# Loads without the zero rows between two heads, shorter masks in two parts, first operands copied in halves, and a new order of the list

### What does this kernel compute?

```python
# attention: r, k, v, w are (4, 8, 768, 48), u is (8, 48)
for t in range(S):
    cur = np.einsum('bhd,bhe->bhde', u[None] * k[:, :, t], v[:, :, t])
    y[:, :, t] = np.einsum('bhd,bhde->bhe', r[:, :, t], state + cur)
    state = w[:, :, t][:, :, :, None] * state + np.einsum('bhd,bhe->bhde', k[:, :, t], v[:, :, t])
# x is y as (4, 768, 384)
h = np.maximum(x.transpose(0, 2, 1) @ w_tok1, 0.0) @ w_tok2     # 768 -> 256 -> 768, over the sequence
u = x + h.transpose(0, 2, 1)
x = u + np.maximum(u @ w_ch1, 0.0) @ w_ch2                      # 384 -> 1536 -> 384
gate = sigmoid(causal convolution of x with 5 taps per channel)
out = (gate * (x @ w_val)) @ w_out                              # 384 -> 384
```

### Which lines change?

- r, k and w of all super units but the first come in two DMAs of 48 rows each in place of one of 112 rows. The rows between, which TensorE's 48-row operands do not read but VectorE's and ScalarE's operations pass over, are zeroed once per buffer: four memsets on GpSimd and one on VectorE, all at the start. Each memset covers rows 32 to 63, and the head rows 32 to 47 are loaded after it.
- The masks hold 1,120 columns in place of 1,792 (levels 1 and 32 are read with a repeated index), and come in two DMAs: levels 2, 4, 8 and 1 early, levels 16 and 32 at "q".
- ScalarE's copy of the plain operands of super unit 0 is made in two instructions, r first and then k, and VectorE's two first carries each wait for their own.
- The list is worked over. Of its 43 lines the first three of each side are shown.

```diff
@@ -35,6 +35,7 @@
 QS = SU // CH
 PH = PAIRS * QS
 LEVELS = (1, 2, 4, 8, 16, 32)
+HEAD_ROWS = (slice(0, D), slice(CH, CH + D))
 JOINS = LEVELS[1:] + (CH,)
 RING, ACC = 0, 2
 PAIR_BANK = (4, 6, 2)
@@ -45,6 +46,9 @@
 SLOTS = 2 * QS + 1
 ZEROS = 5
 MASK = PH // 2 * CH // 2
+MASK_COLS = {2: MASK, 4: MASK, 8: MASK, 1: CH, 16: MASK, 32: CH // 2}
+MASK_AT = {m: (sum(list(MASK_COLS.values())[:n]), cols) for n, (m, cols) in enumerate(MASK_COLS.items())}
+EARLY_MASKS, MASKS = MASK_AT[16][0], sum(MASK_COLS.values())
 
 
 def slot(par, p):
@@ -57,43 +61,43 @@
 ORDER = """
-    r:2 F:0 F:1 W:0 L2:0 L1:0 k:2 c:0 c:1 L4:0 W:1 L8:0 d:2 v:0 F:2 L2:1 w:0 L1:1 c:2 r:3 L4:1 L16:0 W:2 c:3 c:4
-    L8:1 L2:2 k:3 L16:1 L32:0 c:5 L4:2 i:0 w:1 L8:2 w:2 L32:1 d:3 T:0 L16:2 v:1 D:0 R:0 c:6 L1:2 w:3 c:7 w:4 T:1 q:0
-    L32:2 D:1 A:0 c:8 F:3 R:1 v:2 B:0 Z:0 w:5 c:9 w:6 w:7 r:4 A:1 T:2 w:8 B:1 Z:1 D:2 R:2 P:0 L1:3 v:3 W:3 w:9 A:2
...
+    F:0 r:2 W:0 F:1 L2:0 c:0 c:1 L1:0 k:2 L4:0 W:1 L8:0 w:0 d:2 v:0 F:2 L2:1 L1:1 c:2 r:3 L4:1 L16:0 W:2 c:3 c:4
+    L8:1 L2:2 k:3 L32:0 c:5 L16:1 c:6 L4:2 i:0 L8:2 w:1 w:2 d:3 L32:1 T:0 L16:2 v:1 D:0 R:0 L1:2 w:3 c:7 w:4 T:1
+    L32:2 D:1 c:8 q:0 A:0 B:0 F:3 R:1 v:2 w:5 Z:0 c:9 w:6 w:7 T:2 r:4 A:1 w:8 B:1 Z:1 D:2 R:2 P:0 L1:3 v:3 W:3 w:9
...
@@ -252,9 +256,8 @@
         st = sb("st", [P, SLOTS, PAIRS, D])
         ut = sb("ut", [P, PAIRS])[:, :]
         ident = sb("ident", [P, P])
-        own_masks = sb("masks", [P, (len(LEVELS) + 1) * MASK], U8)
-        masks = {m: own_masks[:, n * MASK:(n + 1) * MASK] for n, m in enumerate(LEVELS[1:])}
-        mask_pair = own_masks[:, (len(LEVELS) - 1) * MASK:]
+        own_masks = sb("masks", [P, MASKS], U8)
+        masks = {m: own_masks[:, at:at + cols] for m, (at, cols) in MASK_AT.items()}
         ps = ctx.enter_context(nc.psum_tensor("ps", [P, 8, 512], F32))
 
 
@@ -324,12 +327,15 @@
             return wp_sides[home(s)][0:RD, W_AT[m]:W_AT[m] + PH * CH // m]
 
         first_r_in = sem("first_r_in")
+        rk_gaps = [sem(f"rk_gaps{i}") for i in range(4)]
+        w_gaps = [sem(f"w_gaps{i}") for i in range(3)]
         rk_in = [sem(f"rk_in{i}") for i in range(4)]
         decay_in = [sem(f"decay_in{i}") for i in range(3)]
         v_in = [sem(f"v_in{i}") for i in range(2)]
         u_in, cw_in = sem("u_in"), sem("cw_in")
         w_hi, w_lo = sem("w_hi"), sem("w_lo")
         ident_in, mask_in, zero_done = sem("ident_in"), sem("mask_in"), sem("zero_done")
+        late_mask_in = sem("late_mask_in")
         weighed, plain_done = sem("weighed"), sem("plain_done")
         decay_done = {m: sem(f"decay_done{m}") for m in LEVELS[1:] + (CH,)}
         lev_done = {m: sem(f"lev_done{m}") for m in LEVELS}
@@ -384,7 +390,7 @@
 
         def loaded(s):
 
-            return 32 * landings(s) - (16 if landing(s) == landing(0) else 0)
+            return 64 * landings(s) if s else 16
 
         def carried(s, m):
 
@@ -421,15 +427,26 @@
                     sp.wait_ge(ds_done, 4 * (before + 1))
                 for side in sides:
                     cols = slice(side * PH * CH, (side + 1) * PH * CH)
-                    sp.dma_start(rk_sides[at][0:RD, cols], rk[b, i][:, cols])\
-                        .then_inc(first_r_in if (s, side) == (0, 0) else rk_in[at], 16)
+                    to, of, semaphore = rk_sides[at][:, cols], rk[b, i][:, cols], first_r_in if (s, side) == (0, 0) else rk_in[at]
+                    if s == 0:
+                        sp.dma_start(to[0:RD], of).then_inc(semaphore, 16)
+                    else:
+                        sp.wait_ge(rk_gaps[at], 1)
+                        for rows in HEAD_ROWS:
+                            sp.dma_start(to[rows], of[rows]).then_inc(semaphore, 16)
 
             def load_w(s):
 
                 b, i = divmod(s, SUPERS)
                 need(sp, next_done[1], tenant(s) and tenant(s) + 1)
                 need(sp, decay_done[2], tenant(s))
-                sp.dma_start(w_sides[home(s)][0:RD, :], w[b, i]).then_inc(decay_in[home(s)], 16)
+                to, of = w_sides[home(s)], w[b, i]
+                if s == 0:
+                    sp.dma_start(to[0:RD, :], of).then_inc(decay_in[home(s)], 16)
+                else:
+                    sp.wait_ge(w_gaps[home(s)], 1)
+                    for rows in HEAD_ROWS:
+                        sp.dma_start(to[rows, :], of[rows]).then_inc(decay_in[home(s)], 16)
 
             def load_v(s):
 
@@ -468,11 +485,12 @@
                 elif name == "i":
                     sp.dma_start(ident[:, :], ident_d).then_inc(ident_in, 16)
                 elif name == "q":
+                    sp.dma_start(own_masks[:, EARLY_MASKS:], mask_d[:, EARLY_MASKS:]).then_inc(late_mask_in, 16)
                     sp.dma_start(cw[:, :, :].rearrange("p d t -> p (d t)"), conv_d).then_inc(cw_in, 16)
 
             load_w(0)
             load_rk(0)
-            sp.dma_start(own_masks[:, :], mask_d).then_inc(mask_in, 16)
+            sp.dma_start(own_masks[:, 0:EARLY_MASKS], mask_d[:, 0:EARLY_MASKS]).then_inc(mask_in, 16)
             load_rk(1)
             load_w(1)
             products = waited = None
@@ -514,6 +532,10 @@
                         pool.wait_ge(st_decayed, states_until(s, q) - states_until(SUPERS, 0) - s // SUPERS + 1)
                         nc.gpsimd.tensor_tensor(new, new, ds[0:RD, q], ALU.add).then_inc(st_done, 1)
 
+            nc.gpsimd.memset(w_sides[home(1)][CH // 2:CH, :], 0.0).then_inc(w_gaps[home(1)], 1)
+            nc.gpsimd.memset(rk_sides[landing(2)][CH // 2:CH, :], 0.0).then_inc(rk_gaps[landing(2)], 1)
+            nc.gpsimd.memset(w_sides[home(2)][CH // 2:CH, :], 0.0).then_inc(w_gaps[home(2)], 1)
+            nc.gpsimd.memset(rk_sides[landing(3)][CH // 2:CH, :], 0.0).then_inc(rk_gaps[landing(3)], 1)
             for kind, n, name in PROGRAM:
                 if kind == "att" and name == "D" and n >= SUPERS:
                     states(n)
@@ -528,10 +550,17 @@
                 act.wait_ge(w_in[n], 16)
                 copy(wt[name][:, HI, c0:c0 + cols], raw(n)).then_inc(w_hi, 1)
 
+            def first_operands_of_side(n):
+
+                side, (at, semaphore) = first_rk[home(0)], ((1, first_r_in), (PH * CH, rk_in[landing(0)]))[n]
+                act.wait_ge(semaphore, 16)
+                plain, first = rk_sides[landing(0)][0:RD, at:at + 1], side[0:RD, at:at + 1]
+                steps = [[2, PH * CH // 2], [1, 1]]
+                copy(bass.AP(first.tensor, first.offset, [list(first.ap[0])] + steps),
+                     bass.AP(plain.tensor, plain.offset, [list(plain.ap[0])] + steps)).then_inc(plain_done, 1)
+
             def first_operands(s):
 
-                if s == 0:
-                    act.wait_ge(first_r_in, 16)
                 act.wait_ge(rk_in[landing(s)], loaded(s))
                 need(act, lev_done[1], 4 * tenant(s))
                 steps = [[PH * CH - 1, 2], [2, PH * CH // 2]]
@@ -551,9 +580,12 @@
 
             def att(s, name):
                 if name == "F":
-                    first_operands(s)
                     if s == 0:
+                        first_operands_of_side(0)
+                        first_operands_of_side(1)
                         act.wait_ge(u_in, 16)
+                    else:
+                        first_operands(s)
                     weigh(s)
                 elif s < SUPERS and name in BY_SCALAR:
                     bank, m = bank_of(s, name), int(name[1:])
@@ -703,8 +735,7 @@
                     part = bass.AP(side.tensor, side.offset, [list(side.ap[0])] + steps)
                     decay = decays(0, 1).rearrange("p (n two) -> p two n", two=2)[:, n].unsqueeze(2)
                     dve.wait_ge(semaphore, 16)
-                    if n == 0:
-                        dve.wait_ge(plain_done, 1)
+                    dve.wait_ge(plain_done, n + 1)
                     mul(part, part, decay).then_inc(next_done[1], 1)
 
             def carry(s, m):
@@ -717,8 +748,8 @@
                     .to_broadcast([RD, 2, blocks, m])
                 if m == 1:
                     dve.wait_ge(rk_in[landing(s)], loaded(s))
-                    dve.wait_ge(plain_done, s + 1)
-                    dve.wait_ge(decay_in[home(s)], 16 * max(s - 1, 1))
+                    dve.wait_ge(plain_done, s + 2)
+                    dve.wait_ge(decay_in[home(s)], 32 * max(s - 1, 1) if s else 16)
                 else:
                     dve.wait_ge(lev_done[m], 4 * (s + 1))
                     dve.wait_ge(decay_done[m], s + 1)
@@ -732,6 +763,8 @@
                 dve.wait_ge(lev_done[m], 4 * (s + 1))
                 if s == 0:
                     dve.wait_ge(mask_in, 16)
+                if s == SUPERS and m in (16, 32):
+                    dve.wait_ge(late_mask_in, 16)
                 if INTO[(s, name)]:
                     dve.wait_ge(into_done[landing(s)], INTO[(s, name)])
                 else:
@@ -739,13 +772,13 @@
                 if landed_before(s) is not None:
                     dve.wait_ge(y_done, 4 * (landed_before(s) + 1))
```

(60 more changed lines are left out.)

### What does the profiler show before the change?

How to read it: one execution, slowest core, us unless ns; L and a number is a source line. 1 busy time by engine, 2 the same in 40 slices (tenths; PEclk the granted TensorE clock), 3 DMA queues, 4 the chain that set the end, 5 groups by cost and what they waited for, 6 DMA issues and landing times.

```text
span 615.4 us, 22747 instructions
## 1 busy us (share of the span) xinstructions
PE 586.3 (95%) x10444; PEld 571.7 (93%) x10444; DVE 399.2 (65%) x673; ACT 217.6 (35%) x407; POOL 39.2 (6%) x67
## 2 busy tenths in 40 slices
PE   1877999999999999999999999999999999999997
PEld 1777889999999999999999999999999999999997
DVE  5998798686585793695676595387665282363266
ACT  4248526245224341234235135124332241131233
POOL 0000001101100300300200200200300200000000
PEclk9999799999999999999999999999999999999999
DMA  8634372031031020103105031003000000000001
GB/s 224 191 120 137 112 243 93 15 88 58 2 88 58 20 71 28 32 3 92 54 3 143 4 87 35 25 3 87 2 30 22 6 1 27 2 1 2 27 2 51
DMA packets 14864, 35.19 MB, mean 57 GB/s; under 512 B 1776, under 2 KB 8176, under 8 KB 14768
## 3 DMA queue, kind: packets, MB, share of 16 engines
q1 hardware_dynamic: 11184, 29.01, 16.4%
q10 hardware_dynamic: 3584, 4.72, 2.1%
HBM read 29.01 MB, written 4.72 MB: 55 GB/s over the span
## 4 chain that ended last, share of the span: by engine, by line
PE 89%; DVE 6%; issue 2%; DMA 1%; ACT 1%; SPq 0%; DVEq 0%; ACTq 0%
PE ps L904 89%; DVE rk L677 2%; DMA rk<-in_rk_dram 1%; DVE at L749 1%; DVE gate_last L867 1%; DVE wp L677 0%; DVE rk_next L677 0%; DVE st L766 0%; ACT L524 0%; ACT fk L524 0%; DVE x_last L810 0%; DVE xs L792 0%; ACT ds L524 0%; DVE gate_last L677 0%; DVE xf L845 0%
## 5 line engine op out<-in xcount | busy, mean ns | idle before, releaser
L904 PE MATMUL ps<-hid,ch 128*128 128x256 f32 x1296 | 163.5, 282 | 0.0
L904 PEld LDWEIGHTS ps<-hid,ch 128*128 128x128 f32 x1296 | 156.7, 188 | 0.7
L904 PE MATMUL ps<-us,ch 128*128 128x256 f32 x1188 | 149.2, 282 | 0.5 <-ACT us L524 0.5
L904 PEld LDWEIGHTS ps<-us,ch 128*128 128x128 f32 x1188 | 142.9, 188 | 1.7 <-DVE us L826 0.7
L804 DVE SCALAR_TENSOR_TENSOR hid<-ps,hid 128x512 fp32r<-128x512 f32 x72 | 49.6, 690 | 120.2 <-ACT hid L621 120.1
L621 ACT ACTIVATE hid<-ps 128x512 fp32r<-128x512 f32 x72 | 42.9, 598 | 171.2 <-PE ps L904 170.9
L904 PE MATMUL ps<-rk 48*64 48x32 f32 (+1 forms) x2240 | 46.7, 242 | 18.0 <-DVE rk L677 17.6
L904 PEld LDWEIGHTS ps<-rk 48*64 48x64 f32 (+1 forms) x2240 | 43.4, 161 | 21.5 <-issue 19.3
L867 DVE SCALAR_TENSOR_TENSOR gate<-xf,cw,gate 128x256 f32<-128x256 f32 x132 | 57.1, 478 | 2.1 <-ACT gate L600 1.2
L677 DVE TENSOR_TENSOR rk<-rk,wp 112x1024 f32<-112x1024 f32 x35 | 43.2, 1236 | 11.0 <-PE ps L904 11.0
L677 DVE TENSOR_TENSOR rk_next<-rk_next,wp 112x1024 f32<-112x1024 f32 x25 | 30.5, 1220 | 12.3 <-PE ps L904 12.3
(11 more groups left out here) (94 smaller groups left out, 641.6 us busy)
## 6 DMA issues: line engine op xcount, KB each, us to landing
rk<-in_rk_dram SPq DMA_DIRECT2D x14, 448.0 KB, 6.0
w<-in_w_dram SPq DMA_DIRECT2D x12, 448.0 KB, 3.8
vs<-in_v_dram SPq DMA_DIRECT2D x12, 384.0 KB, 5.9
raw_ch<-in_moe_w_ch_dram SPq DMA_DIRECT2D x12, 384.0 KB, 4.5
rk_next<-in_rk_dram SPq DMA_DIRECT2D x10, 448.0 KB, 4.7
out_dram<-gate ACTq DMA_DIRECT2D x22, 192.0 KB, 2.0
raw_tok<-in_moe_w_tok_dram SPq DMA_DIRECT2D x4, 384.0 KB, 4.6
raw_val<-in_moe_w_val_dram SPq DMA_DIRECT2D x1, 384.0 KB, 5.8
```

The costliest lines, as they stand in the source:

```text
L904: return nc.tensor.matmul(out, lhsT, rhs, start=start, stop=stop, skip_group_check=True, **kw)
```

### What were the times without the change?

| | before |
|---|---|
| median of 3 runs | 616.15 us |
| profiled execution | 617.2 us, span 615.4 us |
| TensorE matmul busy | 586.3 us (95%) |
| VectorE busy | 399.2 us (65%) |
| ScalarE busy | 217.6 us (35%) |
| GpSimd busy | 39.2 us (6%) |
| chain that ended last | TensorE 89%, VectorE 6%, issue 2%, DMA 1%, ScalarE 1% |
| read from HBM | 29.01 MB |

### What was expected?

TensorE was taken to bound the kernel after the first 80 us, VectorE to set the pace at the start. 616.15 - 1.6 (start) - 0.6 (list) = 613.9 us, range 610 to 617.

### Faster or slower?

Slower: a run takes 0.62% more time than it did.

The change makes the kernel slower. It takes 621.18 us (median of 19 runs, 619.11 to 624.36) against 616.92 us for the kernel before (median of 19 runs, 615.49 to 620.14): ratio 1.0062, 95% interval 1.0049 to 1.0074. The prediction said 613.9 us, range 610 to 617.

What follows compares the result with a forecast made beforehand.

Steps and rivals of the forecast that it cites:

- TensorE bounds the kernel after 80 us: After the first 80 us: TensorE is 89% of the chain that ended last, so earlier savings reach the end almost in full.
- nothing changes behind 80 us: After the first 80 us: no VectorE work behind the start is removed, and the sum had no term there.
- the sum (616.15 - 1.6 - 0.6): Whole kernel: 616.15 us less 1.6 for the earlier carries and 0.6 for the list's new order, giving 613.9 us.
- The start: First 80 us: VectorE's first carries end near 11.15 us in place of 12.78, saving 1.6 us.
- the halved copy and the table loaded early: ScalarE at the start: table loaded an estimated 1.6 us sooner; by ScalarE alone the carries could end near 10.7 us.
- a memset of 1.8 us on VectorE: VectorE at the start: a memset of 2,048 columns goes ahead, so its joins end near 9.85 us.
- the list: Order of the work: its new order was put at a gain of 0.6 us.
- smaller loads: DMA queues, 0.76 busy: 384 KB for 448 relieves them, but VectorE hardly waited for them; no gain was priced.
- The clock as the strongest way to lose: Granted clock, 0.52 from 60 to 70 us: another 10 us at half clock costs about 5, giving 619; slower overall 0.12.
- the removal of the dip: Granted clock from 60 to 70 us: if the shifted start removes the 0.52 dip, the kernel takes about 610 us.

### Why was the prediction wrong?

**The main cause.** The shorter masks moved the buffers behind them by 672 bytes. That put `us` and `hid`, the moving operands of the two products of the block 384 -> 1536 -> 384, at a multiple of 512 bytes from their stationary operands, the weights `ch1` and `ch2` (`ch` for both). There most of the 2,484 matmuls of these two groups follow the last after exactly 120 ns (1,147 of 1,244 intervals for `hid`, 993 of 1,146 for `us`), where it was mostly a mix of 115 to 120 ns before. The intervals grew by 1.8 ns on the mean (119.6 to 121.4 for `hid`, 120.3 to 122.1 for `us`), or 2,484 x 1.8 = 4.5 us, and the 108 matmuls of `us_alone` add 0.3; between the first store of the output and the last but two the loss was 4.6 us (456.8 to 461.4). Two kernels show the cause. The changed kernel with 672 unused bytes behind the masks, so that all addresses were as before, took 0.9962 (0.9944 to 0.9981) of the time of the kernel before, in place of 1.0062. And the kernel before, with nothing of the change but 352 unused bytes that make the same distance, took 1.0055 (1.0036 to 1.0073). Moving the buffers from one distance to the other thus costs 0.55% (3.4 us) in the kernel before and 1.0% (6 us) in the changed one. The traces of the two kernels agree better: 4.7 and 4.3 us between the same two stores.

**That TensorE bounds the kernel after 80 us, so that a gain at the start reaches the end: right. That nothing changes behind 80 us: here the prediction failed.** The forecast said that whatever is saved or lost ahead of 80 us reaches the end almost in full, and looked for losses there alone. In a stretch where TensorE is busy 100 of 100 us, whatever lengthens its instructions reaches the end as well. The step that failed is that the sum (616.15 - 1.6 - 0.6) had no term behind 80 us: without a reason given, it held the time between TensorE's matmuls fixed. The term that was missing is 4.6 us. It could have been found in the diff: 1,120 bytes of masks per partition in place of 1,792 are a change of allocation, and every buffer declared behind it moves.

**The start: right in mechanism, on the large side in size.** The prediction let the halved copy and the table loaded early win time on ScalarE, held back by a memset of 1.8 us on VectorE, and forecast the end of the first carries at 11.15 us, 1.6 us early. They ended at 11.50, 1.3 us early. The memset took 1.76 us, and VectorE, not ScalarE, set the time, as forecast: ScalarE's second half copy ended at 9.17 us, before the carries began at 10.21. The joins ended at 10.29 us in place of the 9.85 forecast: the memsets of VectorE began at 1.23 us in place of 0.97, and the idle gaps between them took another 0.2 us. The 12.78 us of the kernel before, from which this is counted, was in part luck: its operands landed late in that trace. Over four traces without the change TensorE's first wait was 12.1 to 12.9 us, over four with it always 11.6, so the start is worth 0.5 to 1.3 us. ScalarE's table load did better than forecast: it ran at 1.21 us, with nothing landed, in place of behind the first operand.

**The whole of the change without its side effect: met at one placement, not at the other.** The sum was 2.2 us (1.6 for the start, 0.6 for the list). With all addresses as before, the change is worth 0.38% of 618.1, or 2.3 us (0.19% to 0.56%). But with `us` and `hid` at a multiple of 512 bytes from `ch` in both kernels, it is worth nothing that can be seen: 1.0062 (1.0049 to 1.0074) with the change, 1.0055 (1.0036 to 1.0073) without it. The first store of the output does not settle it either: it came at 148.6, 147.4, 147.9 and 148.7 us in the four kernels without the change and at 147.2, 147.0, 147.7 and 146.1 in the four with it. So the change saves something between nothing and 2.3 us, and that one of the two comparisons met the sum may be luck. What smaller loads, the granted clock and the list each add stays open. For the list alone, nothing was found: with 32 bytes of padding the new list ran at 0.9966 and the old one at 0.9948 of the time before, the intervals overlapping.

**The clock as the strongest way to lose: it did not come.** The prediction feared a longer stretch like the one from 60 to 70 us at a granted clock of 0.52. After the change 50 to 60 us ran at 0.83 and 60 to 70 us at 0.83, from 80 to 600 us it was 1.00 as before. The loss is not the clock's: it grows while the granted clock is 1.00, the upper of the two levels, 2.4 GHz. The prices of this rival were wrong too. It put 5 us on one more stretch of 10 us at half clock and about 610 us on the removal of the dip. But 10 runs of the kernel before on one chip had a mean granted clock of 1.000, so no such dip, and took 619.3 us (median); the 13 with 0.989 to 0.997 took 616.6. Of the changed kernel, eight runs at 0.999 or 1.000 took 621.8 us, eleven at 0.989 to 0.994 took 620.7. Runs without the dip were not faster; why they were a little slower is open.

**How the cause was found, and a first rule that fell.** The first theory was that slow means the same byte of a 64-byte line for both operands. By it, 32 bytes in the kernel before should have cost 4.7 us; they saved 6 us (0.9902, 0.9869 to 0.9936). The distance is what counts: with 32 unused bytes ahead of all buffers the kernel before took 618.07 us, with the 32 bytes behind the masks 610.66, and `us` and `hid` lie at the very same addresses in both; `ch` is 32 bytes further on in the first. That 512 bytes is the period is not shown: of the distance four remainders over 512 bytes were seen: 0 (about nine tenths at 120 ns), 160, 32 and 192 (most at 113 or 114 ns), from slow to fast. Which period the effect has, where its best place is, and what in the memory or the engine makes it, stays open. It is not 64 bytes, since 0 and 192 are the slowest and the fastest, and hardly 128, since the changed kernel took 457.1 us between the two stores at 160 and 455.0 at 32.

The Trainium skill, page "SBUF — State Buffer", section "SBUF: two separate sides", says that TensorE never waits on anyone, and gives the weight loads a second, independent read port. By that, where the two operands lie should not matter to TensorE. In this case it does: their distance alone changes the mean time between matmuls from 116.8 to 121.6 ns (`hid` with `ch`, in the kernel before with 32 and with 352 unused bytes), and here the measurement decides. The Trainium skill, page "TensorE: Matmul & The Clock Gate", section "Back-to-back issue gap", gives N/2.4 + 2.5 ns for the isolated gap between warm matmuls, which for 256 columns is an estimate of 109 ns, and says that in a stream of weight loads and matmuls both set the spacing. The traces are in line with the second: the commonest intervals are 113 to 120 ns, above the estimate, and the weight loads became slower with the matmuls (188 to 192 ns).

### What carries over to other kernels?

When a change resizes, adds or removes a buffer, list the addresses of the operands of the bounding engine's inner loop before and after; if they moved against each other, add unused bytes so that they do not, and judge the change by that kernel. When an engine is busy all the time and a page shows more time for the same count of the same shape (here 163.5 to 165.7 us), look at the start-to-start intervals of that group before looking at the schedule. In a kernel bound by matmuls it is worth trying a few paddings by themselves: here 32 bytes in the kernel before were worth 1.0% (0.6% to 1.3%), more than twice what the change itself brings (0.38% at best). And when a step is priced from a single trace of before, look how much its start moves from run to run: here TensorE's first wait in the kernels without the change moved by 0.8 us.

### What did the runs show of the hardware?

- The time from one 128x128 by 256-column fp32r matmul to the next, each with its own weight load, depends on the distance of the moving from the stationary operand inside a partition: exactly 120 ns for 87% to 92% of the intervals at a multiple of 512 bytes, a mix of mostly 113 to 120 ns at the remainders 32, 160 and 192, with a mean of 116.8 to 117.0 at best (remainder 192).
- `x2s` with `val` have a multiple of 512 bytes between them in all eight kernels, and in all of them 120 ns is their commonest interval (212 to 258 of 286); no padding behind the masks reaches that pair.
- The best distance for 256 columns is not the best for 384: the 384-column matmuls of `xs` with `tok` mostly follow each other after 173 or 174 ns at the remainder 160 (112 of 138 intervals in the kernel before), and after 176 to 178 ns at 192 (78 of 138), from one trace each.
- ScalarE's table load ran at 1.20 or 1.21 us, with nothing landed, in the four kernels whose first ScalarE instruction waits for one semaphore, and only when the operands had landed, at 8.17 to 9.00 us, in the four where two waits stand ahead of it. No run changed the number of waits alone.
